# Another slot table for the first round of h and output products in an attention and MLP kernel

## The diff under test

Three entries of the tables for round 1. The first half of h keeps its first chunks in slot 0 and has the rest in slots 2 and 3. The transposes of tile 0 go from slot 2 to slot 3. The second half of h goes from slots 3, 4, 5 to slots 4, 6, 7. The first output chunks go from slot 9 to slot 8. H_SLOT of tile 1 becomes 35 (it was 33), TURN_SLOT 31 (it was 30); the slot of the last output chunks stays 39.

```diff
-IN_0 = {1: {(0, 0): (0, 1), (1, 0): (2, 3), (2, 0): (4, 5)},
+IN_0 = {1: {(0, 0): (0, 1), (2, 0): (2, 3), (3, 0): (4, 5)},
...
-TURN = {1: (2, 1), 2: (4, 1), 6: (1, 1), 7: (1, 1)}
-IN_1 = {1: {(3, 0): (0, 1), (4, 0): (2, 3), (5, 0): (4, 5)},
+TURN = {1: (3, 1), 2: (4, 1), 6: (1, 1), 7: (1, 1)}
+IN_1 = {1: {(4, 0): (0, 1), (6, 0): (2, 3), (7, 0): (4, 5)},
...
-OUT_0 = {1: {(9, 0): (0, 1, 2), (10, 0): (3, 4, 5), (11, 0): (6, 7)},
+OUT_0 = {1: {(8, 0): (0, 1, 2), (10, 0): (3, 4, 5), (11, 0): (6, 7)},
```

## The program it belongs to

```python
# attention: q, k, v are 4 x 12 x 448 x 64, cap = 30
scores = q @ k^T / sqrt(64)
scores = cap * tanh(scores / cap)
attn = softmax(scores)
x = (attn @ v) laid out as (4 * 448) x 768
# MLP: w_in 768 x 1024, w_out 1024 x 768
h = x @ w_in
solu = h * softmax(h)
ln = (solu - mean(solu)) / sqrt(var(solu) + 1e-6) * g_ln
out = ln @ w_out
```

## The kernel as it stood

| | before |
|---|---|
| median of 3 runs | 443.58 us (443.31 to 447.56) |
| profiled execution, its own time | 443.59 us |
| its span | 441.8 us |
| TensorE matmul (PE) busy | 423.2 us (96%) |
| VectorE (DVE) busy | 289.2 us (65%) |
| ScalarE (ACT) busy | 254.6 us (58%) |
| GpSimd (POOL) busy | 183.4 us (42%) |

### One profiled run, no edit

The page is one execution under the profiler, slowest core; times in us unless marked ns, Lnnn a source line. Parts: engine busy times, 40 slices in busy tenths (PEclk is TensorE's granted clock), DMA queues, the critical chain, the costliest instruction groups (busy, mean ns, idle before and its releaser), DMA issues.

```text
span 441.8 us, 5988 instructions
## 1 busy us (share of the span) xinstructions
PE 423.2 (96%) x2116; PEld 315.0 (71%) x2116; DVE 289.2 (65%) x479; ACT 254.6 (58%) x291; POOL 183.4 (42%) x210
## 2 busy tenths in 40 slices
PE   5799999769999999999999999999999999999997
PEld 1333466635686768787787877877877878889997
DVE  6788799979756956665766657676676660654440
ACT  5999896664866765466554656567456612122211
POOL 2087646745963573550825507447080003220000
PEclk9999999897999999999999999999999999999999
DMA  8847531444343232231322313323210000000011
GB/s 216 216 136 217 157 99 56 131 124 118 103 132 96 80 93 73 82 92 36 114 63 82 89 35 92 92 80 102 62 40 19 18 19 36 1 0 36 19 37 53
DMA packets 25902, 36.97 MB, mean 84 GB/s; under 512 B 4368, under 2 KB 24080, under 8 KB 25872
## 3 DMA queue, kind: packets, MB, share of 16 engines
q1 hardware_dynamic: 25728, 36.59, 28.2%
q10 hardware_dynamic: 144, 0.00, 0.0%
HBM read 31.07 MB, written 5.51 MB: 83 GB/s over the span
## 4 chain that ended last, share of the span: by engine, by line
PE 85%; DVE 7%; issue 2%; ACT 2%; DMA 1%; POOL 1%; SPq 1%; DVEq 0%; POOLq 0%; ACTq 0%
PE pv_ps L742 15%; PE out_ps L818 7%; PE h_ps L782 7%; PE out_ps L820 7%; PE out_ps L819 7%; PE h_ps L784 7%; PE h_ps L783 7%; PE s_ps L730 6%; PE s_ps L731 5%; PE s_ps L727 4%; PE s_ps L794 3%; DVE tile_sum L554 2%; PE s_ps L782 2%; PE s_ps L784 2%; PE s_ps L783 2%
## 5 line engine op out<-in xcount | busy, mean ns | idle before, releaser
L451 ACT ACTIVATE p<-s_ps,cap_sb 112x896 f32<-112x896 f32 x96 | 96.3, 1003 | 78.5 <-PE s_ps L731 70.7
L554 DVE TRANSPOSE_TENSOR_REDUCE tile_sum<-p 128x28 f32<-128x896 f32 x96 | 106.0, 1105 | 34.5 <-ACT p L457 34.0
L457 ACT ACTIVATE p<-p,cap_sb 112x896 f32<-112x896 f32 x96 | 109.1, 1137 | 3.0
L742 PE MATMUL pv_ps<-p,v 112*64 112x448 f32 x384 | 78.2, 550 | 0.0
L730 PE MATMUL s_ps<-q_mix,k_lo 128*112 128x448 f32 x144 | 54.7, 380 | 5.8 <-ACT p L451 4.8
L818 PE MATMUL out_ps<-wout_hi,lnt_lo 128*128 128x384 f32 x168 | 58.3, 347 | 0.0
L820 PE MATMUL out_ps<-wout_hi,lnt_hi 128*128 128x384 f32 x168 | 56.8, 338 | 0.0
L742 PEld LDWEIGHTS pv_ps<-p,v 112*64 112x64 f32 x384 | 25.7, 138 | 43.6 <-issue 43.3
L819 PE MATMUL out_ps<-wout_lo,lnt_hi 128*128 128x384 f32 x168 | 56.7, 338 | 0.0
L782 PE MATMUL h_ps<-win_hi,x_lo 128*128 128x512 f32 x132 | 54.8, 415 | 0.5 <-POOL x_lo L396 0.5
L731 PE MATMUL s_ps<-q_mix,k_hi 128*112 128x448 f32 x144 | 53.8, 374 | 0.0
(11 more groups left out here) (114 smaller groups left out, 662.5 us busy)
## 6 DMA issues: line engine op xcount, KB each, us to landing
q_raw<-qT SPq DMA_DIRECT2D x72, 112.0 KB, 2.6
k_raw<-kT SPq DMA_DIRECT2D x72, 112.0 KB, 2.7
v<-vP SPq DMA_DIRECT2D x48, 112.0 KB, 2.5
out<-out_rows SPq DMA_DIRECT2D x28, 192.0 KB, 1.9
solu<-w_in SPq DMA_DIRECT2D x6, 512.0 KB, 3.5
out_rows<-w_out SPq DMA_DIRECT2D x4, 384.0 KB, 3.3
wout_odd<-w_out SPq DMA_DIRECT2D x4, 384.0 KB, 3.7
x_ring<-qT SPq DMA_DIRECT2D x6, 224.0 KB, 3.3
```

What stands on the lines that cost most here:

```text
L451: act.activation(p[group % PROBS][0:QT, :, :], score_bank(group)[0:QT, :, 0:S], ACT.Tanh, scale=cap_sb[0:QT, 3:4]).then_inc(tanh_done, 1)
L457: act.activation(rows, rows, ACT.Exp, bias=cap_sb[0:QT, 4:5], scale=cap_sb[0:QT, 1:2]).then_inc(exp_done, 1)
L554: dve.tensor_reduce(tile_sum[:, g, :], p[group % PROBS][:, :, :].rearrange("p e (b j) -> p (e b) j", j=32), AX.X, ALU.add, apply_transpose ...
L742: last = pe.matmul(pv_ps[e * D:(e + 1) * D, 0:S], v[n % 2][:, e, g, :], probs[0:QT, e, :], start=(g == 0), stop=(g == NQ - 1))
```

## Forecast, written ahead of the run

The prediction took VectorE to cap TensorE's gain in round 1: 3.1 us of its idle time plus 2.3 us before slot 40 make 5.4 us, less 0.3 given back, so 443.6 - 5.1 = 438.5 us, range 436.6 to 441.8 us.

## Timing with the edit

Run time went down by 1.1%.

| | before | changed |
|---|---|---|
| median | 443.8 us (443.31 to 447.56, 4 runs) | 439.98 us (438.36 to 440.98, 4 runs) |
| ratio to before, 95% interval | | 0.9886 (0.9852 to 0.9921) |
| profiled execution, its own time and span | 443.59 and 441.8 us | 440.98 and 439.2 us |
| slot 40 starts | 114.91 us | 111.69 us |
| VectorE's last wout split ends | 111.98 us | 109.56 us |

The changed kernel is 1.1% faster. Both are inside the forecast range; the first is 1.5 us above the forecast 438.5 us, the second on it.

What follows compares the result with a forecast made beforehand.

Steps and rivals of the forecast that it cites:

- The tanh waits and the low clock after them go; TensorE alone would win 6 to 7 us.: Slots 34 to 36: 4.8 us of score waits shrink to 1 to 1.5 us; TensorE alone wins about 6 to 7 us.
- VectorE caps that.: Round 1: VectorE's work is unchanged, busy 20.9 of 24 us from 88 to 112, so only 3.1 us can go.
- 3.1 + 2.3 = 5.4 us at slot 40, 0.3 given back.: Slot 40: 3.1 us of VectorE idle plus 2.3 us between 112.6 and 114.9 go; 0.3 us is given back.
- The q and k loads come earlier, as their split now precedes the statistics.: Before slot 40: VectorE's wout split precedes h's statistics, so q and k loads come earlier and 2.3 us can go.
- Behind slot 40 nearly all reaches the end.: After slot 40 TensorE is the limit, so nearly all of the 5.4 us reaches the end.
- The way to no gain: GpSimd's inverse root for tile 1, before pair 10's second split, delays slot 40 to about 116 us; kernel 444.7 us.

## Review

### Why the prediction was right on the time, and in one step wrong

Two traces of the changed kernel are meant below: the first is of a run of 440.98 us, the second of a run of 438.06 us.

**Main cause.** The change gains because it takes away two delays that cover each other, and taking away either alone gives nothing that can be told from noise. In the kernel before, the slot that opens the next round (slot 40, 114.91 us) waited for a chain that does not touch TensorE behind the last chunk of h (93.35 us): statistics of h on VectorE, a wout split behind them, the q and k loads behind that split's wout load (issued at 105.27 us), and GpSimd's split of pair 10. Beside it TensorE had 4.8 us of tanh waits and a low clock, which ended just 0.96 us ahead of the chain. With the statistics put two slots later alone, those loads went out at 99.24 us, but the tanh waits grew to 5.8 us and the kernel took 0.9987 (0.9957 to 1.0018) of the time before. With the bare slots filled by dummy matmuls alone, the clock stayed full through them but TensorE waited 2.71 us for pair 10, and the ratio was 1.0002 (0.9981 to 1.0024). The changed tables do both, and gave 0.9886 and, timed again, 0.9852. The two together without the rest of the change were not tried.

**The clock is part of the gain.** The changed kernel's eight runs had a mean clock of 0.992 to 1.0, the runs of the kernel before mostly 0.984 to 0.988. At the same 0.992 two runs of the kernel before took 442.29 and 442.31 us, and two of the changed kernel 440.98 and 439.39 us. So at an equal clock the change was worth 1.3 to 2.9 us, an estimate from four runs, and the rest of the 3.8 to 6.5 us came with the clock. The higher clock alone did not do it: the dummy matmuls raised it to 0.992 in the median run, and the time stayed.

**"The tanh waits and the low clock after them go; TensorE alone would win 6 to 7 us."** The tanh waits of 2.52, 1.19 and 1.10 us went. The step that failed is the one on what replaces them: the prediction left 1 to 1.5 us of waiting, and there were 4.79 us in the first trace and 2.43 + 1.44 us in the second, the 4.79 and 2.43 us because TensorE ran ahead to slot 36 and stood for GpSimd's split of pair 9. The kernel before reached that slot at 97.84 us, when the split had been done since 95.41 us, so no wait in its trace named it. In the first trace the clock fell during the 4.79 us, to 0.57 in 96 to 104 us. The 6 to 7 us were not worked out: 4.8 us less 1 to 1.5 us leaves 3.3 to 3.8 us, and the rest was given to the clock without a sum. What the change is worth without VectorE in the way was measured: 8.0 us (442.52 against 434.50 us, with most of VectorE's wout splits left out of both), the clock's part included.

**"VectorE caps that."** Right. With VectorE lightened by 5.7 us the changed kernel takes 434.5 us and not 438.5 to 440. With the pair 9 load issued earlier, the wait at slot 36 fell from 4.79 to 1.01 us, and the kernel (440.85 us) was no faster: in its trace an output chunk waited 1.44 us for VectorE's last wout split, and slot 40 came at 110.16 us. In the first trace VectorE was busy for 38.6 of the 40 us from 72 to 112 us.

**"3.1 + 2.3 = 5.4 us at slot 40, 0.3 given back."** Slot 40 came 3.2 us earlier in the first trace and 114.91 - 109.49 = 5.4 us earlier in the second. The second is the case that the sum describes, in which VectorE alone limits: its last wout split ended at 108.79 us, 3.2 us earlier than before, and slot 40 came 0.7 us behind it. Where pair 9's load lands late, TensorE limits too and 2.2 us are missing. Of the 3.1 us of VectorE's idle time, 2.4 us were squeezed out in the first trace (0.7 left); its last split ended 2.4 us earlier. Luck has a hand in how near both come to the forecast: the trace of the kernel before, from which the sum starts, had a low clock in 80 to 88 us that put slot 40 up to 1.6 us later, and that two other traces with the same matmuls up to there did not have.

**"The q and k loads come earlier, as their split now precedes the statistics."** Right: 98.04 against 105.27 us, and slot 40 no longer waited for them.

**"Behind slot 40 nearly all reaches the end."** Right: 3.2 us at slot 40, 2.6 us at slot 41 (115.35 against 117.93), 441.8 - 439.2 = 2.6 us at the end of the span.

**The way to no gain**, GpSimd's inverse root of the variance ahead of its split of pair 10, did not happen: in the first trace the split of pair 10 was done at 108.65 us, 3.0 us ahead of slot 40.

**The output chunks moved by one slot** were not priced apart. With them put back behind the V product the kernel took 442.22 us, ratio 0.9951 (0.9922 to 0.9979). Its trace shows a 3.01 us wait for the tanh behind the exponential of h, and accounts for only 0.7 us; the rest goes with a lower clock (0.988 to 0.992 in its ten runs), part of it ahead of these slots. How much of the gain that part carries stays open.

### What to carry to other kernels

Where an engine waits in a stretch, ask what it would wait for if that wait were gone: the next resource (here a load and split two slots ahead, and VectorE at 97% busy) is not named as a wait in the old trace, as it was done in time. The time at which it was done stands there, though (95.41 us), and can be set against the time at which the engine will arrive. A move in a shared slot table also moves work on the other engines and in the transfer queue; an in-order queue that waits for one engine's step holds back loads that do not need it. When two delays run beside each other, removing one shows nothing, so an experiment on one alone does not say that it is free. And before two traces are compared at a slot, see whether they differ ahead of the edit: here a low clock there made up 1.6 of 3.2 us.

### What the runs showed of the hardware that was not expected

The same idle gap of TensorE does or does not bring the low clock. The wait of 2.27 us ahead of the transposes was followed by a granted clock of 0.79 in 80 to 88 us in the kernel before, and by 1.00 in the two kernels made from it by late statistics and by filler, with gaps of 2.27 and 2.28 us at the same place. With the pair 9 load moved, a 3.06 us gap had no low clock behind it. The time of one program goes with it: the kernel before ran in 442.29 us at a mean clock of 0.992 and in 447.23 us at 0.976, the changed one in 438.36 us at 1.0 and in 440.98 us at 0.992. The Trainium skill, page "TensorE: Matmul & The Clock Gate", section "What's actually happening", says that the gate has two states, 1.2 and 2.4 GHz, and that the same kernel starts with a different number of slow matmuls from run to run. These runs agree: the first twelve score matmuls took 4.96 us in the trace of the kernel before and 4.27 us in the first trace of the changed kernel, with no edit between them. The same goes for steps inside the kernel, where the score matmuls of round 1 last 0.37 or about 0.57 us.

VectorE and GpSimd slow each other. In the kernel before one wout split took 1.71 us at 102.18 us while GpSimd's q split beside it took 1.73 us (from 103.16 us), against 0.97 us at 108.73 us with GpSimd idle, and 1.14 us for the q split elsewhere. The Trainium skill, page "GPSIMD Engine Reference", section "1. Specifications", says that GpSimd's SBUF interfaces are shared with VectorE, with contention where a VectorE instruction has two SBUF inputs; the wout split has two, and these rows agree.
